# Recurrence and two MLPs on one core: buffers on 64-byte lines, operands moved in two parts of 48 rows

**Trace summary.** One profiled execution on the slowest core, in us unless ns is written; L12 is line 12 of the kernel. 1 busy time (PEld: TensorE's weight loads), 2 busy tenths in 40 slices (PEclk: granted clock), 3 DMA queues, 4 the chain that ended last, 5 costly groups with the idle time before them and its releaser, 6 DMA issues.

```text
span 1633.0 us, 37676 instructions
## 1 busy us (share of the span) xinstructions
PE 1476.8 (90%) x15888; PEld 1285.6 (79%) x15888; DVE 811.0 (50%) x1396; ACT 422.4 (26%) x862; POOL 364.6 (22%) x310
## 2 busy tenths in 40 slices
PE   2278687989989999999969999999999999999998
PEld 1266566977977877877868888888999898898887
DVE  7958754866957866853212234233333333333333
ACT  1122342343334334333223222111111111111111
POOL 4121453333323332321234300202020202020000
PEclk9987688999999999998989999999999999999999
DMA  6645685056047135121021220101010101000011
GB/s 178 165 117 154 154 210 134 13 157 179 22 121 195 41 104 148 33 60 39 9 60 46 74 78 1 36 0 36 0 36 0 35 0 35 0 0 0 0 48 48
DMA packets 89418, 112.94 MB, mean 69 GB/s; under 512 B 10952, under 2 KB 67400, under 8 KB 89288
## 3 DMA queue, kind: packets, MB, share of 16 engines
q1 hardware_dynamic: 89288, 111.05, 25.1%
HBM read 78.73 MB, written 32.28 MB: 68 GB/s over the span
## 4 chain that ended last, share of the span: by engine, by line
PE 79%; issue 9%; POOL 3%; POOLq 3%; ACT 2%; DVE 2%; DMA 1%; SPq 0%; DVEq 0%
PE banks L1499 22%; PE banks L1509 21%; PE banks L871 11%; PE banks L880 10%; PE banks L641 2%; POOLq L1276 2%; PE banks L754 1%; PE banks L733 1%; ACT low L955 1%; PE banks L721 1%; PE banks L704 1%; DVE nvmak L1161 1%; PE banks L713 1%; PE banks L758 1%; PE banks L769 1%
## 5 line engine op out<-in xcount | busy, mean ns | idle before, releaser
L1499 PE MATMUL banks<-x2t,u 128*128 (+1 forms) x1536 | 380.6, 394 | 0.0
L1509 PE MATMUL banks<-u,hid 128*128 128x320 f32 x2304 | 362.9, 309 | 0.0
L1509 PEld LDWEIGHTS banks<-u,hid 128*128 128x128 f32 x2304 | 350.7, 188 | 13.4 <-issue 0.9
L1603 DVE SCALAR_TENSOR_TENSOR hid<-banks,hid 128x512 fp32r<-128x512 f32 x192 | 132.8, 692 | 408.9 <-ACT hid L1589 408.9
L1499 PEld LDWEIGHTS banks<-x2t,u 128*128 128x128 f32 x1536 | 282.1, 188 | 56.5
L1589 ACT ACTIVATE hid<-banks 128x512 fp32r<-128x512 f32 x192 | 114.9, 598 | 569.2 <-PE banks L1499 569.2
L871 PE MATMUL banks<-xt,wi 128*128 128x512 f32 x768 | 197.3, 400 | 22.1 <-issue 14.0
L880 PE MATMUL banks<-wo,hid 128*128 128x320 f32 x1152 | 183.8, 309 | 5.7 <-POOL hid L1314 5.7
L880 PEld LDWEIGHTS banks<-wo,hid 128*128 128x128 f32 x1152 | 175.4, 188 | 14.2 <-POOL hid L1314 6.4
L871 PEld LDWEIGHTS banks<-xt,wi 128*128 128x128 f32 x768 | 141.8, 191 | 50.0 <-issue 15.2
L1314 POOL TENSOR_TENSOR hid<-shared,hid 128x512 fp32r<-128x512 f32 x96 | 123.6, 1288 | 222.0 <-ACT hid L1034 221.7
(11 more groups left out here) (115 smaller groups left out, 1538.6 us busy)
## 6 DMA issues: line engine op xcount, KB each, us to landing
scaled_operands<-made SPq DMA_DIRECT2D x41, 416.8 KB
made<-kbaw SPq DMA_DIRECT2D x41, 312.0 KB
kb<-scaled_operands SPq DMA_DIRECT2D x24, 416.0 KB
raw<-w SPq DMA_DIRECT2D x8, 640.0 KB, 5.8
lam<-scaled_operands SPq DMA_DIRECT2D x24, 209.6 KB
at<-scaled_operands SPq DMA_DIRECT2D x24, 208.0 KB
raw<-w SPq DMA_DIRECT2D x8, 512.0 KB, 4.1
rt<-rvt SPq DMA_DIRECT2D x96, 40.0 KB
```

Of the source, the lines that this page charges most:

```text
L1499: mm = pe.matmul(self.p_up[f][:], self.u1[:, par, w, f * 128:(f + 1) * 128], self.xt[:, bass.ds(n, 1), x, :].rearrange("p o t -> p (o t)") ...
L1509: mm = pe.matmul(self.p_dn[t][:, 0:D], self.hid[:, f, h, t * 128:(t + 1) * 128], self.u2[:, par, w, f, :], start=(f == 0 and i == 0), stop ...
L1603: dve.scalar_tensor_tensor(out=ex.hid[:, f, 1, :], in0=ex.p_up[f][:], scalar=0.0, in1=ex.hid[:, f, 0, :].bitcast(F32), op0=ALU.max, op1=AL ...
```

**Old kernel.**

| what | value |
|---|---|
| median of 3 runs | 1648.69 us (1639.8 to 1657.26) |
| the profiled execution | 1634.67 us |
| its span, mean granted clock | 1633.0 us, 0.967 |
| TensorE matmul busy | 1476.8 us (90%) |
| VectorE busy | 811.0 us (50%) |
| ScalarE busy | 422.4 us (26%) |
| GpSimd busy | 364.6 us (22%) |
| chain that ended last, TensorE's share | 79% |
| the same, DMA's share | 1% |
| moved | 112.94 MB, mean 69 GB/s |
| operands stored from `made` | 41 times 416.8 KB |
| kb, at, lam loaded | 24 times 416.0, 208.0, 209.6 KB |

**Task.**

```python
def _attn_ref(r, k, v, w, a, b):            # (4, 8, 768, 40) each
    state = np.zeros((B, H, D, D))
    for t in range(S):
        y[:, :, t] = np.einsum('bhd,bhde->bhe', rt, state)
        Sa = np.einsum('bhde,bhe->bhd', state, at)
        state_decay = state * wt[:, :, None, :] - np.einsum('bhd,bhe->bhde', Sa, bt)
        state = state_decay + np.einsum('bhd,bhe->bhde', vt, kt)
...
x = y as (3072, 320)                         # 320 = 8 heads of 40
h = x @ w_in                                 # to 2048
x = (h - np.tanh(h)) @ w_out                 # back to 320
p = probs / (probs.sum(-1) + 1e-9)
for e in range(4):                           # 320 to 1024 to 320
    out += p[:, e:e+1] * (np.maximum(x @ w1[e], 0) @ w2[e])
```

**Patch.** Buffers are allocated at multiples of 64 bytes instead of 32, and one slot of `made` grows from 1282 to 1296 words, so that each slot begins on such a multiple. The loads of raw operands, the stores of scaled ones and the loads of kb, at and lam are cut by rows: 0 to 47 and 56 to 103 where the buffer has been filled before. At a buffer's first use the parts are 0 to 55 and 56 to 103, so that the filler rows get their values; a store takes all rows for the first four units only. The raw load still is three transfers, the store becomes two, and each of the three loads becomes two. The counts waited for follow. ROWS is 48 and LINE is 64.

```diff
 def sb(name, shape, dt=F32):
-    return outer.enter_context(nc.sbuf_tensor(name, shape, dt))
+    return outer.enter_context(nc.sbuf_tensor(name, shape, dt, align_bytes=LINE))
-made = sb("made", [128, MADES, MADE])
+made = sb("made", [128, MADES, -(-MADE // 16) * 16])
...
 def raw_parts(eng, i):
     to, a = raw_of(i), WW + OP_A
-    eng.dma_start(to[0:PR, 0:a], kbaw[i, :, 0:a]).then_inc(raw_op_in[slot(i)], 16)
-    eng.dma_start(to[0:HALF, a:a + 2 * C], kbaw[i, 0:HALF, a:a + 2 * C]).then_inc(...)
-    eng.dma_start(to[HALF:PR, a:a + 2 * C], kbaw[i, HALF:PR, a + 2 * C:a + 4 * C]).then_inc(...)
+    top, bottom = row_parts(before(i) is None)
+    eng.dma_start(to[top, 0:a + 2 * C], kbaw[i, top, 0:a + 2 * C]).then_inc(...)
+    eng.dma_start(to[bottom, 0:a], kbaw[i, bottom, 0:a]).then_inc(...)
+    eng.dma_start(to[bottom, a:a + 2 * C], kbaw[i, bottom, a + 2 * C:a + 4 * C]).then_inc(...)
+
+def row_parts(filled):
+    return slice(0, PR - ROWS if filled else ROWS), slice(PR - ROWS, PR)
...
 def store_operands(i):
     sp.wait_ge(scaled, 2 * (i + 1))
-    sp.dma_start(scratch[i, :, :], raw_of(i)[0:PR, WW:MADE]).then_inc(op_stored[slot(i)], 16)
+    for part in row_parts(i < 4):
+        sp.dma_start(scratch[i, part, :], raw_of(i)[part, WW:MADE]).then_inc(op_stored[slot(i)], 16)
...
 def load_kb(p):
...
-    sp.dma_start(kb[:, p % 2, ...], both[:, :, 0:OP_A]).then_inc(kb_in[p % 2], 16)
+    for part in row_parts(p < 2):
+        sp.dma_start(kb[part, p % 2, ...], both[part, :, 0:OP_A]).then_inc(kb_in[p % 2], 16)
```

More of the change, by code:

```diff
@@ L50 @@
 PIECES = 8
+LINE = 64
 DENSE_WORDS = 5 * F1 + 2 * NF1 * D + 6 * TOK + 2 * 2 * TOK + 2 * 3 * TOK + 2 * 3 * TOK
+ROWS = 48
 W1P, W2P = F1 // PIECES, F1 // 128 // PIECES
@@ L189, in recurrence_and_first_mlp @@
     own = sb("own", [128, GH])
-    sb("between", [128, (ex.dense_at - -(-nc.sbuf_base // 32) * 32) // 4])
+    sb("between", [128, (ex.dense_at - -(-nc.sbuf_base // LINE) * LINE) // 4])
     assert nc.sbuf_base == ex.dense_at, (nc.sbuf_base, ex.dense_at)
@@ L210, in raw_of @@
         if t < MADES:
-            return made[:, t, :]
+            return made[:, t, 0:MADE]
         return (spare[:, t - MADES, :] if t < RING else shared[:, t - RING, :])[:, 0:MADE]
@@ L224, in raw_parts @@
         to, a = raw_of(i), WW + OP_A
-        eng.dma_start(to[0:PR, 0:a], kbaw[i, :, 0:a]).then_inc(raw_op_in[slot(i)], 16)
-        eng.dma_start(to[0:HALF, a:a + 2 * C], kbaw[i, 0:HALF, a:a + 2 * C]).then_inc(raw_op_in[slot(i)], 16)
-        eng.dma_start(to[HALF:PR, a:a + 2 * C], kbaw[i, HALF:PR, a + 2 * C:a + 4 * C]).then_inc(raw_op_in[slot(i)], 16)
+        top, bottom = row_parts(before(i) is None)
+        eng.dma_start(to[top, 0:a + 2 * C], kbaw[i, top, 0:a + 2 * C]).then_inc(raw_op_in[slot(i)], 16)
+        eng.dma_start(to[bottom, 0:a], kbaw[i, bottom, 0:a]).then_inc(raw_op_in[slot(i)], 16)
+        eng.dma_start(to[bottom, a:a + 2 * C], kbaw[i, bottom, a + 2 * C:a + 4 * C]).then_inc(raw_op_in[slot(i)], 16)
+    def row_parts(filled):
+        return slice(0, PR - ROWS if filled else ROWS), slice(PR - ROWS, PR)
     def rows(s):
@@ L366, in load_raw @@
             if j is not None:
-                sp.wait_ge(op_stored[slot(j)], 16 * uses(j))
+                sp.wait_ge(op_stored[slot(j)], 32 * uses(j))
                 sp.wait_ge(lt_full, j + 1)
@@ L372, in store_operands @@
             sp.wait_ge(scaled, 2 * (i + 1))
-            sp.dma_start(scratch[i, :, :], raw_of(i)[0:PR, WW:MADE]).then_inc(op_stored[slot(i)], 16)
+            for part in row_parts(i < 4):
+                sp.dma_start(scratch[i, part, :], raw_of(i)[part, WW:MADE]).then_inc(op_stored[slot(i)], 16)
         def both_units(p):
             for i in (2 * p, 2 * p + 1):
-                sp.wait_ge(op_stored[slot(i)], 16 * uses(i))
+                sp.wait_ge(op_stored[slot(i)], 32 * uses(i))
             return scratch[2 * p:2 * p + 2, :, :].rearrange("j p w -> p j w")
@@ L386, in load_kb @@
                 sp.wait_ge(low_full, p - 1)
-            sp.dma_start(kb[:, p % 2, :, :, :, :].rearrange("p j a q t -> p j (a q t)"), both[:, :, 0:OP_A])\
-                .then_inc(kb_in[p % 2], 16)
+            for part in row_parts(p < 2):
+                sp.dma_start(kb[part, p % 2, :, :, :, :].rearrange("p j a q t -> p j (a q t)"), both[part, :, 0:OP_A])\
+                    .then_inc(kb_in[p % 2], 16)
         def load_a(p):
@@ L395, in load_a @@
                     sp.wait_ge(sma_full[j], NB * (p - 1))
-            a = at[:, p % 2, :, :, :].rearrange("p j q t -> p j (q t)")
-            sp.dma_start(a, both[:, :, OP_A:OP_LAM]).then_inc(at_in[p % 2], 16)
+            for part in row_parts(p < 2):
+                sp.dma_start(at[part, p % 2, :, :, :].rearrange("p j q t -> p j (q t)"), both[part, :, OP_A:OP_LAM])\
+                    .then_inc(at_in[p % 2], 16)
         def load_decays(p):
@@ L404, in load_decays @@
                 sp.wait_ge(state_ready, p - 1)
-            sp.dma_start(lam[:, p % 2, :, :, :].rearrange("p j q t -> p j (q t)"), both[:, :, OP_LAM:OPW])\
-                .then_inc(lam_in[p % 2], 16)
+            for part in row_parts(p < 2):
+                sp.dma_start(lam[part, p % 2, :, :, :].rearrange("p j q t -> p j (q t)"), both[part, :, OP_LAM:OPW])\
+                    .then_inc(lam_in[p % 2], 16)
         def turned_input(p, which):
@@ L461, in raw_piece @@
                 last = LAST_RAW[piece_slot(i)]
-                sp.wait_ge(op_stored[slot(last)], 16 * uses(last))
+                sp.wait_ge(op_stored[slot(last)], 32 * uses(last))
                 sp.wait_ge(lt_full, last + 1)
@@ L739, in scores @@
             if j == 0:
-                pe.wait_ge(kb_in[p % 2], 16 * (p // 2 + 1))
-                pe.wait_ge(at_in[p % 2], 16 * (p // 2 + 1))
+                pe.wait_ge(kb_in[p % 2], 32 * (p // 2 + 1))
+                pe.wait_ge(at_in[p % 2], 32 * (p // 2 + 1))
                 pe.wait_ge(r_in[p % 3], 64 * (p // 3 + 1))
@@ L947, in save_turned_answers @@
             if p == 0:
-                act.wait_ge(op_stored[RING + 1], 16)
+                act.wait_ge(op_stored[RING + 1], 32)
             act.activation(ut[:, :, :, :].rearrange("p j q t -> p (j q) t"),
@@ L1095, in inverse @@
                     elif c:
-                        dve.wait_ge(op_stored[RING + 1], 16)
+                        dve.wait_ge(op_stored[RING + 1], 32)
                     ins = dve.transpose(lu[:, :, :], ld[:, :, :].rearrange("p h t -> p t h"))
@@ L1150, in mask_ur @@
             if p == 0:
-                dve.wait_ge(op_stored[RING], 16)
+                dve.wait_ge(op_stored[RING], 32)
             dve.tensor_tensor(out=nu[:, :, :, :, :].rearrange("p s j q t -> p s (j q) t"),
@@ L1167, in save_result @@
             dve.wait_ge(y_full, p + 1)
-            dve.wait_ge(lam_in[p % 2], 16 * (p // 2 + 1))
+            dve.wait_ge(lam_in[p % 2], 32 * (p // 2 + 1))
             if p:
@@ L1280, in decay_state @@
             pool.wait_ge(st_read, p + 1)
-            pool.wait_ge(lam_in[p % 2], 16 * (p // 2 + 1))
+            pool.wait_ge(lam_in[p % 2], 32 * (p // 2 + 1))
             both = st[:, g:g + 2, :, :].rearrange("p j q e -> p (j q) e")
@@ L1352, in __init__ @@
         self.probs, self.w1, self.w2, self.out = probs, w1, w2, out
-        place = [-(-nc.sbuf_base // 32) * 32]
-        self.dense_at = (nc.sbuf_usable_end - DENSE_WORDS * 4) // 32 * 32
+        place = [-(-nc.sbuf_base // LINE) * LINE]
+        self.dense_at = (nc.sbuf_usable_end - DENSE_WORDS * 4) // LINE * LINE
         def low(name, shape, dt=F32):
```

**After the run.** New time over old: 0.9914, so faster.

The kernel with the change took 1631.19 us (1625.03 to 1641.03, 9 runs), the kernel before 1648.69 us (1639.8 to 1657.26, 9 runs). The ratio is 0.9914, with a 95% interval of 0.9889 to 0.9939: 14 us faster (0.0086 x 1648.7), just inside 1%. Runs over 1.5% above the fastest of their kernel in the same session are left out throughout: one of 2384 us and five of 1658 to 1660 us of the kernel before, and one of 2851 us of the row cut alone.

What follows compares the result with a forecast made beforehand. The first 800 us or so, where the change acts, were taken as bound by compute engines and their hand-overs, not bytes. Gains of 3 to 7 us less 1 lost made 4 us, from 1648.7 to about 1644 us, range 1628 to 1657.

Steps and rivals of the forecast that it cites:

- the forecast sum: Whole kernel: 3 to 7 us gained, 1 lost, so 4 us, from 1648.7 to about 1644 us.
- The late raw load: Chain at 98.82 us: one raw operand lands late, 7.23 us, before VectorE scans; shortening it gives 2 to 4 us.
- the forecast third: Late landing at 98.82 us: assumed to shorten by a third to a half, giving 2 to 4 us.
- Round trips of stored operands: At the start of the kernel: faster round trips may give 1 to 3 us more.
- Filler rows: Transfers after a buffer's first use: eight rows between 48 and 56 removed, 8 of 104 or 7.7% of those bytes.
- I expect nothing from alignment in the engines: Engines: no gain, as GpSimd takes 0.76 us on the odd-strided made buffer and 0.75 on the line-aligned spare one.
- none of the change acts in the last 633 us: Last 633 us: TensorE is busy for 628.26 us and none of the changed transfers is in them.
- The added issues: Sync queue: 120 more issues at about 0.32 us each; two or three before the late load cost about 1 us.
- the way to a slower result: Recurrence: added issues delay each of 24 pairs by one issue, 8 us, giving about 1656 us; slower by over 1% 0.07.

**Why the prediction was right on the side and too small in the size.**

- **Outcome.** Foreseen were 1644 us, a range of 1628 to 1657 and most likely a change within 1%. Measured were 1631.2 us for 1648.7, ratio 0.9914 (0.9889 to 0.9939). The range held it and the change is within 1%. But the forecast sum was a gain of 4 us, made of 3 to 7 us gained and 1 lost, and the measured gain is 14 by the ratio. Even the sum's best case, 6 us, stops at 1642.7 us. The time fell in the range because the range was wider than anything in the sum, and that is luck.
- **The main cause is the row cut,** the split of the operand transfers into two parts by rows. With the cut by rows alone, at the old places, the kernel had a ratio of 0.9900 (0.9864 to 0.9937); with the new buffer places on multiples of 64 bytes alone, 0.9969 (0.9941 to 0.9997). At an equal granted clock (a fit over 153 runs gives 1.02 us less for each 0.001 of clock) the cut alone is worth 7.9 us, the places alone 4.7 us, both 10.2 us, each with a standard error of 1 to 1.3. The direction and the place of the gain, the transfers of the recurrence, were foreseen; this term was put at 2 to 6 us net of its cost and was larger.
- **The late raw load shortened as foreseen, but it isn't what decides.** It was named as the one landing that VectorE waits for, with 2 to 4 us to be had. It fell from 7.23 to 4.93 us, by the forecast third, and the scan behind it starts at 101.43 us instead of 106.07, as the load also begins 2.3 us earlier. With only the stores and reloads cut, the uncut raw load fell to 4.63 us, so it wasn't its own shape alone that delayed it. But with all 104 rows moved as 56 and 48 it took 7.16 us and the kernel had the whole gain, 1634.2 us at equal clock for 1634.1.
- **Round trips of stored operands** were put at 1 to 3 us. With the stores and reloads alone cut the time fell by 5.9 us at equal clock, and by 4.2 (standard error 1.1) against the kernel before of the same session. This is the term of the cut that was too small. Which waits of the pairs give it isn't shown.
- **Filler rows.** They were given as what the change removes, 7.7% of the bytes of these transfers. With all 104 rows moved, as 56 and 48, the ratio was 0.9914 all the same. At equal clock the kernel took 1634.2 us for 1634.1, the difference with a standard error of 1.3, so their saving has no share that shows in the time.
- **The failed step: "I expect nothing from alignment in the engines".** It was argued from GpSimd alone, 0.76 us in the odd-strided `made` and 0.75 us in `spare`. That comparison couldn't decide it. `spare` was taken to lie on a line, but it lies a multiple of 64 bytes behind the start of the block of weights and tokens, which moved by 32 bytes to reach a multiple of 64. So `spare` was off by 32 bytes itself. For GpSimd the conclusion holds all the same (a mean of 742 ns in `made` before and 745 after, 775 and 776 in `spare`). But x2t moved with that block, and TensorE reads x2t in 1536 up matmuls: 394 ns became 392, 380.6 us in all became 376.7, in a stage in which TensorE is busy for 628 of 633 us. With that one block moved and nothing else changed the ratio was 0.9963 (0.9937 to 0.9989). From the last pair's decay of the state to the end the five kernels with the block on 64 take 844.3 to 845.6 us and the four without 848.7 to 849.9, so the term put at nothing is worth about 4 us. The claim that none of the change acts in the last 633 us was true of the transfers only.
- **The added issues.** 1 us of cost was foreseen, and 8 us as the way to a slower result. The cost is there and is paid back. In front of the late load the store's two issues take 1.46 us where one took 0.30, close to the 1 us foreseen; but the first two issues of the load behind them take 1.42 us where they took 2.61. That a cut could make a raw load's issues cheaper was not in the forecast. With stores and reloads alone cut, with the same added issues, the kernel was 5.9 us faster at equal clock, not slower. The sync queue's timeline of one unit at the start, before and after:

```profile
2.49 0.33 SPq L225 DMA_DIRECT2D made<-kbaw  x1
2.87 0.48 SPq L226 DMA_DIRECT2D made<-kbaw  x1
3.39 0.51 SPq L227 DMA_DIRECT2D made<-kbaw  x1
```

```profile
2.18 0.41 SPq L228 DMA_DIRECT2D made<-kbaw  x1
2.63 0.36 SPq L229 DMA_DIRECT2D made<-kbaw  x1
3.04 0.42 SPq L230 DMA_DIRECT2D made<-kbaw  x1
```

  All engines wait at the start until seven units are issued, so VectorE's first scan moved from 11.7 to 10.5 us. It stood at 10.5 us also with the raw loads alone cut, and at 11.7 with all but these cut. This 1.2 us was not in the sum at all.
- **The granted clock.** It was left out of the sum. Of the nine kernels timed, the four whose stores and reloads go in parts of 48 or 56 rows have mean clocks of 0.9595 to 0.9639, the four with no operand transfer cut at such rows (the kernel before, the two with only buffers moved, and the one in parts of 52) 0.9573 to 0.9585, and the one with only the raw loads cut 0.9597. Before to after it is 0.9573 to 0.9619, worth about 4.7 us at 1.02 us for 0.001. With the 10.2 us at equal clock that makes 14.9, against 14 measured. That the clock rises because of the cut is suggested by these means, which have standard errors of 0.0006 to 0.0023; no run here isolates it.
- **Why the cut helps stays open.** With two parts of 52 rows, the same number of transfers and bytes as with 56 and 48, the kernel took 3.8 us (standard error 1.3) more at equal clock. Measured against the kernel before of the same session it is 2.7 us (standard error 1.6), which chance could give. The Trainium skill, in "DMA: Bandwidth & Descriptors", section "Why a DMA increments its semaphore by 16 and not by 1", says that a transfer uses the largest number of engines up to 16 that divides the slowest dimension of both sides. By that rule 104 and 52 rows would go over 13 engines, 56 over 14 and 48 over 16. The runs agree in direction, 1638.0 us for 52 rows and 1634.2 for 56 and 48 at equal clock; how many engines a transfer used is not seen in any of these rows, so this is argued and not shown. A rival is the cut into two transfers as such: the parts of 52 kept 8.1 us of gain where the new places alone gave 5.4 (standard errors 1.1).

**What to carry to other kernels.**

Try a cut of a transfer by its rows and measure it: 104 rows in two parts of 48 and 48, or 56 and 48, gave 5 to 9 us here at equal clock, and the bytes it saved gave nothing that shows. Try more than one place to cut; two parts of 52 did less well here, though not clear of noise. Look also at the transfers that aren't cut, since they landed sooner. When a layout change moves buffers, list every buffer whose address modulo 64 changes and look at what reads it in the stage that is bound by that engine, however far from the edit. Before taking a buffer as the aligned example, work out its address. Set each run against the kernel before of its own session. And where single runs differ in granted clock by 0.01, which was 10 us here, compare stages and the runs at an equal clock, not two spans.

**What the runs showed that was not expected.**

- In the experts' stage the up matmul, which streams 512 columns of x2t, takes 394 ns (median and mean) in the four kernels with x2t 32 bytes past a multiple of 64 and 392 in the five with it on a multiple (1536 matmuls, 380.6 and 376.7 us before and after). This is not a rule for every matmul of the shape: the first MLP's up matmul, whose operands moved by the same 32 bytes, has a median of 393 ns in all nine. What makes the difference is open.
- An issue's cost on the sync queue differs with its shape: at the start, 0.33 us for 104 rows of the raw operands, 0.47 to 0.51 us for the parts of 64 and 40 rows, 0.36 to 0.42 us for parts of 56 and 48 rows. Later in the kernel the same issues also took longer, 1.39 us for the 104 rows in front of the late load.
- Transfers that the change doesn't touch land sooner, by the page's issues after (the last figure is the median us to landing; before it was 3.7 and 5.8). It goes with the cut of the stores and reloads: w_out lands in 4.0 to 4.4 us in the five kernels that have it and in 4.9 to 5.8 in the four that don't. By what way is not shown.

```profile
vnat<-vn SPq DMA_DIRECT2D x24, 160.0 KB, 2.6
...
spare<-w_out SPq DMA_DIRECT2D x8, 320.0 KB, 4.1
```
